# Eight staging places for w3, 1e-9 added as a tile, and a first stage in new orders on five engines

### Which function is being tuned?

```python
q_s = exp(q - max(q, -1));  q_s = q_s / (sum(q_s, -1) + 1e-09)
k_s = exp(k - max(k, 2));   k_s = k_s / (sum(k_s, 2) + 1e-09)
kv  = einsum('bhsd,bhse->bhde', k_s, v)
x   = einsum('bhsd,bhde->bhse', q_s, kv)          # then tokens x 512
x   = ((x @ w1) * (x @ w2) @ w3) @ w_out          # d_ff = 1024
p   = probs / (probs.sum(-1) + 1e-09)
out = sum over e of p[:, e] * (max(x @ ew1[e], 0) @ ew2[e])
```

### Which lines change?

- w3 gets eight staging places instead of two, so no load of w3 waits for a place. They lie in memory that the mixture uses later, and loads and sums of the mixture wait for the splits of w3 instead.
- The 1e-9 of the attention's denominators is a tile, set once, and is added with a tensor_tensor instruction instead of one with a scalar operand.
- GpSimd rounds three of four pieces of w_out, four of eight of w3 (and subtracts one), and most forms of x for the first three blocks, with some of their low parts and differences. VectorE copies four of the eight pieces of W.
- The order of the first stage is new on all five queues: loads, ScalarE, VectorE, GpSimd and TensorE. The three banks shared by transposed queries and x go round in a written order. The first mixture products start between the last attention products, and the fixed order reaches to the fourth mixture unit.

The diff, cut to its core:

```diff
-    w3_stage = [stage, at("w3_stage1", [P, 1024], F32, ACC + 32768)]
+    W3_PLACE = [None, ACC + 32768, UF, UF + 4096, UF + 8192, UF + 12288, SUMS, SNAP]
+    w3_stage = [stage] + [at(f"w3_stage{m}", [P, 1024], F32, W3_PLACE[m]) for m in range(1, KF)]
+    eps = at("eps", [P, TT * H], F32, SM + 576)
...
+        W3_HI_ACT, W3_HI_POOL = (0, 4, 5, 6), (1, 2, 3, 7)
+        W3_LO_DVE, W3_LO_POOL = (0, 1, 2, 4, 5, 6, 7), (3,)
+        WOUT_HI_ACT, WOUT_HI_POOL = (2,), (0, 1, 3)
+        W_COPY_ACT, W_COPY_DVE = (1, 2, 3, 4), (0, 5, 6, 7)
...
             def w3_piece(m):
-                if m >= 2:
-                    sp.wait_ge(w3t_split, m - 1)
-                sp.dma_start(w3_stage[m % 2][:], moe_w3t[m]).then_inc(w3_in[m % 2], 16)
+                sp.dma_start(w3_stage[m][:], moe_w3t[m]).then_inc(w3_in[m], 16)
...
             w_out(0)
+            w3_piece(0)
             w_out(1)
             w_out(2)
+            w_out(3)
             w3_piece(1)
-            w_out(3)
             w3_piece(2)
+            queries(0)
             keys(0)
...
+            def w3t_part_hi(m):
+                pool.wait_ge(w3_in[m], 16)
+                if m >= 2:
+                    pool.wait_ge(w_ready, m - 1)
+                nc.gpsimd.tensor_scalar(w3t[HI][:, m % 2].rearrange("p c n -> p (c n)"), w3_stage[m][:], 1.0, 0.0,
+                                        ALU.mult, ALU.add).then_inc(w3t_hi_pool, 1)
...
+            def w_out_hi(j):
+                pool.wait_ge(wout_in[j], 16)
+                nc.gpsimd.tensor_scalar(wout[HI][:, 2 * j:2 * j + 2, :], wout_raw[:, 2 * j:2 * j + 2, :], 1.0, 0.0,
+                                        ALU.mult, ALU.add).then_inc(wout_hi_pool, 1)
+
+            def form_hi(u, form):
+
+                pb = u % NPB
+                if form not in PLACE:
+                    pool.wait_ge(t_raw[pb][form - T1], u // NPB + 1)
+                else:
+                    x_for_form(pool, pb, form)
+                nc.gpsimd.tensor_scalar(xf[pb][:, form, HI], of_form(pb, form), 1.0, 0.0, ALU.mult, ALU.add).then_inc(f_hi[pb][form], 1)
+
+            w_out_hi(0)
+            w_out_hi(1)
+            w_out_hi(3)
+            w3t_part_hi(1)
+            w3t_part_hi(2)
             mix_rows(0)
             query_shift(0)
+            w3t_part_hi(3)
+            w3t_part_lo(3)
+            query_shift(1)
             query_norm(0)
...
+            query_norm(2)
+            weight_form(0, A22)
+            weight_form(0, A11)
...
+            form_hi(0, B21)
+            form_hi(0, B11)
...
                 dve.wait_ge(qchain, 2 * i + 1)
-                nc.vector.tensor_scalar_add(qsum[i % 2][:], qsum[i % 2][:], EPS).then_inc(qchain, 1)
+                dve.wait_ge(eps_set, 1)
+                nc.vector.tensor_tensor(qsum[i % 2][:], qsum[i % 2][:], eps[:], ALU.add).then_inc(qchain, 1)
...
                 dve.wait_ge(k_exp, b + 1)
-                nc.vector.tensor_scalar_add(rden[b % 2][:], dens[b % 2][:], EPS).then_inc(den_added, 1)
+                dve.wait_ge(eps_set, 1)
+                nc.vector.tensor_tensor(rden[b % 2][:], dens[b % 2][:], eps[:, 0:PAIRS], ALU.add).then_inc(den_added, 1)
...
-            w_part(0, 0, 3)
-            w_part(1, 0, 2)
-            w_part(0, 3, 4)
-            w_part(1, 2, 4)
+            w_part(0, 0, 4)
+            w_part(1, 0, 4)
             w_part(2, 0, 4)
-            w_part(3, 0, 4)
-            key_transpose(0, 0, 2)
-            w_part(4, 0, 1)
...
-            mix_a11(0)
-            attend(4, 0)
-            mix_a12(0)
+            key_transpose(3, 4, 5)
+            mix_a11(0)
+            kv(3, 0, 4)
+            attend(3, 0)
+            query_transpose(3, 2, 3)
+            mix_s1(0)
...
-            for n in range(3, NM):
+            for n in range(4, NM):
                 mix_slot(n)
```

More of the change, by code:

```diff
@@ L128, in attention_then_two_mixtures @@
         q_in = [sem(f"q_in{i}") for i in range(3)]
-        w3_in = [sem(f"w3_in{i}") for i in range(2)]
+        w3_in = [sem(f"w3_in{m}") for m in range(KF)]
         wout_in = [sem(f"wout_in{j}") for j in range(KF // 2)]
@@ L182, in attention_then_two_mixtures, with count_in, w3t_hi, w3t_split @@
         block = ctx.enter_context(nc.Block())
+        W3_HI_ACT, W3_HI_POOL = (0, 4, 5, 6), (1, 2, 3, 7)
+        W3_LO_DVE, W3_LO_POOL = (0, 1, 2, 4, 5, 6, 7), (3,)
+        WOUT_HI_ACT, WOUT_HI_POOL = (2,), (0, 1, 3)
+        W_COPY_ACT, W_COPY_DVE = (1, 2, 3, 4), (0, 5, 6, 7)
+        MADE_FIRST, MADE_SECOND = (A22, A11, A12, S3, S1, S4, S2), (A12, A11, S1, S2, S3, A22, S4)
+        RING_ORDER = (
[6 rows of a table added]
+        )
+        def count_in(order, piece, semaphore):
+            return semaphore, order.index(piece) + 1
+        def w3t_hi(m):
+            return count_in(W3_HI_POOL, m, w3t_hi_pool) if m in W3_HI_POOL else count_in(W3_HI_ACT, m, w3t_hi_act)
+        def w3t_split(m):
+            return count_in(W3_LO_POOL, m, w3t_lo_pool) if m in W3_LO_POOL else count_in(W3_LO_DVE, m, w3t_lo_dve)
+        def wout_hi(j):
+            return count_in(WOUT_HI_POOL, j, wout_hi_pool) if j in WOUT_HI_POOL else count_in(WOUT_HI_ACT, j, wout_hi_act)
+        def w_copied(m):
+            return count_in(W_COPY_DVE, m, w_copied_dve) if m in W_COPY_DVE else count_in(W_COPY_ACT, m, w_copied_act)
         def kx_evicted(n):
@@ L189, in ring_released @@
         def ring_released(n):
-            i, r = n // (2 * PAIRS), n % (2 * PAIRS)
-            return (qt_copied, PAIRS * i + r + 1) if r < PAIRS else (x_copied, PAIRS * i + r - PAIRS + 1)
+            kind, i, c = RING_ORDER[n]
+            return (qt_copied if kind == "q" else x_copied), PAIRS * i + c + 1
         def query_bank(i, c):
-            return RING[(2 * PAIRS * i + c) % 3]
+            return RING[RING_ORDER.index(("q", i, c)) % 3]
         def x_bank(i, c):
-            return RING[(2 * PAIRS * i + PAIRS + c) % 3]
+            return RING[RING_ORDER.index(("x", i, c)) % 3]
         def spans(i):
@@ L280, in mix_piece @@
                 if m == 0:
-                    sp.wait_ge(w3t_split, KF - 1)
+                    sp.wait_ge(*w3t_split(0))
                 else:
                     sp.wait_ge(form_ready[A22], m)
+                    if m <= 2:
+                        sp.wait_ge(form_ready[A11], m)
+                        sp.wait_ge(form_ready[A12], m)
+                        sp.wait_ge(pool_sum, 4 * m)
                 sp.dma_start(stage[:], moe_w12[m]).then_inc(u1_in, 16)
+            w_out(0)
             w3_piece(0)
-            w_out(0)
             w_out(1)
             w_out(2)
+            w_out(3)
             w3_piece(1)
-            w_out(3)
             w3_piece(2)
+            queries(0)
             keys(0)
             w3_piece(3)
-            queries(0)
+            queries(1)
+            queries(2)
             w3_piece(4)
-            values(0)
[L298 to L305, removed]
+            w3_piece(7)
+            w3_piece(6)
+            sp.dma_start(pr[:], probs).then_inc(probs_in, 16)
+            w3_piece(5)
+            keys(1)
+            values(1)
+            values(0)
+            mix_piece(0)
+            queries(3)
             keys(2)
-            queries(3)
-            mix_piece(0)
             values(2)
+            queries(4)
+            mix_piece(1)
             keys(3)
-            queries(4)
             values(3)
             queries(5)
-            for m in range(1, KF):
+            for m in range(2, KF):
                 mix_piece(m)
@@ new lines, in weight_sum @@
+            def weight_sum(m, i):
+                at_sum = m * 4 + SUM_ORDER.index(i)
+                pool.wait_ge(u1_in, (m + 1) * 16)
+                if m == 0 and i == 0:
+                    pool.wait_ge(*w3t_split(6))
+                if 1 <= m <= 2:
+                    pool.wait_ge(form_ready[(S1, S2, S3, S4)[i]], m)
+                if i == 0:
+                    nc.gpsimd.tensor_tensor(sums[:, 0], rA21, rA22, ALU.add).then_inc(pool_sum, 1)
+                elif i == 2:
+                    nc.gpsimd.tensor_tensor(sums[:, 2], rA11, rA21, ALU.subtract).then_inc(pool_sum, 1)
+                elif i == 1:
+                    pool.wait_ge(pool_sum, at_sum)
+                    nc.gpsimd.tensor_tensor(sums[:, 1], sums[:, 0], rA11, ALU.subtract).then_inc(pool_sum, 1)
+                else:
+                    pool.wait_ge(pool_sum, at_sum)
+                    nc.gpsimd.tensor_tensor(sums[:, 3], rA12, sums[:, 1], ALU.subtract).then_inc(pool_sum, 1)
@@ L368, in _, with made_before @@
+            def weight_sums(m):
+                for i in SUM_ORDER:
+                    weight_sum(m, i)
             MADE = (A11, S2, A12, S1, S3, A22, S4)
+            def made_before(m, form):
+                order = MADE_FIRST if m == 0 else MADE_SECOND if m == 1 else MADE
+                return m * 7 + order.index(form)
             def weight_form(m, form):
                 pool.wait_ge(u1_in, (m + 1) * 16)
+                if form in SUM_OF:
```

(389 more changed lines are left out.)

165 lines of the change are left out of this document (64 added, 101 removed), and 6 rows, old and new, of the table RING_ORDER.

### Where does the old version spend its time?

One profiled execution on the slowest core, in us unless ns is written; L12 is line 12 of the kernel. 1 busy time (PEld: TensorE's weight loads), 2 busy tenths in 40 slices (PEclk: granted clock), 3 DMA queues, 4 the chain that ended last, 5 costly groups with the idle time before them and its releaser, 6 DMA issues.

```text
span 1125.5 us, 16828 instructions
## 1 busy us (share of the span) xinstructions
PE 1113.3 (99%) x6160; PEld 1020.3 (91%) x6160; DVE 700.1 (62%) x1084; ACT 318.5 (28%) x641; POOL 395.7 (35%) x510
## 2 busy tenths in 40 slices
PE   8999999999999999999999999999999999999998
PEld 7877999999999999988999889998899998899987
DVE  6779676676779875555555555555555555555555
ACT  5788621212124332112221112221122211222111
POOL 1591633334355562313234132341323422234210
PEclk9999999999999999999999999999999999999999
DMA  7840000000000101001001010010100101001012
GB/s 292 317 160 1 20 20 1 20 20 19 20 20 1 56 4 35 26 13 38 19 19 37 0 38 19 19 37 0 37 19 19 38 0 37 19 19 38 1 57 112
DMA packets 12606, 46.78 MB, mean 42 GB/s; under 512 B 1552, under 2 KB 1552, under 8 KB 11536
## 3 DMA queue, kind: packets, MB, share of 16 engines
q1 hardware_dynamic: 12560, 46.18, 11.7%
HBM read 41.46 MB, written 4.72 MB: 41 GB/s over the span
## 4 chain that ended last, share of the span: by engine, by line
PE 95%; DVE 3%; POOL 1%; ACT 0%; issue 0%; DMA 0%; SPq 0%; DVEq 0%; ACTq 0%
PE bank L1203 31%; PE bank L1205 31%; PE bank L1204 31%; PE bank L1247 1%; PE bank L1273 1%; POOL qb L342 1%; PE bank L1260 1%; DVE qsum L848 0%; DMA wout_raw<-in_moe_w_out 0%; PE bank L1232 0%; DVE whole L961 0%; DVE xf L891 0%; POOL qb L349 0%; DVE kneg L826 0%; DVE w3t_lo L812 0%
## 5 line engine op out<-in xcount | busy, mean ns | idle before, releaser
L1203 PE MATMUL bank<-xf,uf 128*128 128x384 f32 x966 | 324.2, 336 | 2.5 <-DVE bank L912 0.8
L1205 PE MATMUL bank<-xf,uf 128*128 128x384 f32 x966 | 323.4, 335 | 0.0
L1204 PE MATMUL bank<-xf,uf 128*128 128x384 f32 x966 | 323.1, 334 | 0.0
L1023 DVE SCALAR_TENSOR_TENSOR acc<-bank,pg,acc 128x512 f32<-128x512 f32 x270 | 202.8, 751 | 168.9 <-PE bank L1205 168.9
L612 ACT ACTIVATE hT<-bank 128x384 fp32r<-128x384 f32 x192 | 94.1, 490 | 497.7 <-DVE bank L994 426.8
L1205 PE MATMUL bank<-u,hT 128*128 128x512 f32 x576 | 225.1, 391 | 0.0
L1204 PE MATMUL bank<-u,hT 128*128 128x512 f32 x576 | 224.9, 391 | 0.0
L1203 PE MATMUL bank<-u,hT 128*128 128x512 f32 x576 | 224.0, 389 | 0.0
L1203 PEld LDWEIGHTS bank<-xf,uf 128*128 128x128 f32 x966 | 181.4, 188 | 7.2 <-issue 3.1
L1204 PEld LDWEIGHTS bank<-xf,uf 128*128 128x128 f32 x966 | 181.4, 188 | 1.9
L1205 PEld LDWEIGHTS bank<-xf,uf 128*128 128x128 f32 x966 | 181.3, 188 | 0.0
(11 more groups left out here) (107 smaller groups left out, 1188.8 us busy)
## 6 DMA issues: line engine op xcount, KB each, us to landing
stage<-in_exp_w SPq DMA_DIRECT2D x16, 512.0 KB, 3.3
u_raw<-in_exp_w SPq DMA_DIRECT2D x15, 512.0 KB, 3.3
kT<-in_k SPq DMA_DIRECT2D x4, 1152.0 KB, 8.9
qb<-in_q SPq DMA_DIRECT2D x6, 768.0 KB, 7.3
out<-acc SPq DMA_DIRECT2D x18, 256.0 KB, 2.0
vb<-in_v SPq DMA_DIRECT2D x4, 1024.0 KB, 5.8
stage<-in_moe_w SPq DMA_DIRECT2D x8, 512.0 KB, 3.3
stage<-in_moe_w3t SPq DMA_DIRECT2D x4, 512.0 KB, 3.2
```

The source lines that it names most:

```text
L1023: nc.vector.scalar_tensor_tensor(acc[:, tile, :], O_BANK[t % TT], scale, acc[:, tile, :], ALU.mult, ALU.add).then_inc(acc_added, 1)
L1203: nc.tensor.matmul(ps, w_hi_, x_hi_, start=start, stop=False, skip_group_check=onto)
L1204: nc.tensor.matmul(ps, w_hi_, x_lo_, start=False, stop=False, skip_group_check=onto)
L1205: return nc.tensor.matmul(ps, w_lo_, x_hi_, start=False, stop=stop, skip_group_check=onto)
```

### How long did it take before?

| | before |
|---|---|
| time, median of 3 runs | 1127.8 us (1127.54 to 1127.94) |
| span of the profiled execution | 1125.5 us |
| TensorE matmuls busy | 1113.3 us, 99% |
| VectorE busy | 700.1 us, 62% |
| ScalarE busy | 318.5 us, 28% |
| GpSimd busy | 395.7 us, 35% |
| granted TensorE clock | full in all 40 slices |

### Faster or slower?

Change in run time: +0.91%.

The changed kernel takes 1137.72 us (median of 4 runs, 1136.93 to 1138.47) against 1127.67 us before (median of 4 runs, 1127.27 to 1127.94): the ratio is 1.0091, 95% interval 1.0079 to 1.0103, so it is slower by 10.05 us, where 4 us less were forecast. The profiled execution took 1136.93 us and spans 1135.1 us.

What follows compares the result with a forecast made beforehand. TensorE was taken to bound the kernel, its work unchanged. Of 5.1 us idle seen about 4 return, plus 1 hidden, less 1 for new waits: 4 us less, 1123.8 us, between 1119.5 and 1129.

Steps and rivals of the forecast that it cites:

- moving splits from the full VectorE and ScalarE to the nearly idle GpSimd: First stage, 80 to 120 us: VectorE and ScalarE 87 to 94% busy, GpSimd nearly idle in the second half; moving splits evens this.
- The 1 us set aside for new waits: First stage: 1 us taken back from the gain for new waits on GpSimd.
- The additions of 1e-9: On VectorE, 6.3 and 3.0 us; as tile additions expected near the shortest such small instructions, freeing several us.
- The idle time to be won: TensorE, first stage: 5.1 us seen, 1 to 3 us more estimated behind short gaps, at most about 7 us.
- The wait for w3 at 20 us: TensorE gap of 1.1 us waiting for the low part of w3; eight staging places should close it.
- the start came no earlier: Kernel start: a GpSimd rounding of about 1.6 us now leads to the first product, so no earlier start.
- Two readings behind it: VectorE and ScalarE 87 to 94% busy, 80 to 120 us; GpSimd rounding of 1024 numbers about 1.6 us, from 405 ns for 256.
- The other side: First mixture products: GpSimd falls behind in fixed order, TensorE stands some 7 us longer, 1131 us; slower by over 0.2%: 0.17.

### Why was the prediction wrong?

**Main cause.** The change gave GpSimd work that reads SBUF while VectorE runs subtractions with two inputs from SBUF (the low parts: a tile less its rounded part), and the two engines hold each other up there. With every GpSimd instruction of the first stage turned into memsets, which write and read nothing ("GpSimd only writing" below), and all orders, waits and other engines kept, the changed kernel took 1119.65 us instead of 1137.72: 18.1 us of its time go with the collision. GpSimd was also somewhat lighter in that run (busy 93.8 us up to 140 us, against 110.7 us), and what this alone gave was not separated. The kernel before treated alike went only from 1127.55 to 1126.86 us. So the new arrangement would have won 7.2 us, and the collision took more than twice that. And with twelve unused GpSimd subtractions put into GpSimd's idle time the kernel before took 1152.7 us, with memsets in the same place 1128.31 us: GpSimd's reads cost, its being busy does not.

**The step that failed** was that moving splits from the full VectorE and ScalarE to the nearly idle GpSimd evens out their load. It treated the engines' busy times as independent. In the changed kernel VectorE's low parts of x went from a mean of 1053 and 972 ns (two groups) to 1759 and 1821 ns; with GpSimd only writing they took 946 and 949 ns, and low parts of w3 1224 ns instead of 2580. For these three groups, against the run with GpSimd only writing, that is 11 x 0.81 + 5 x 0.87 + 6 x 1.36 = 21.4 us of VectorE's time up to 140 us, while its instructions became fewer (112 against 121 before). VectorE was busy 19.90 of the 20 us from 80 to 100 us, and TensorE idled 4.7 us in that stretch. The 1 us set aside for new waits was for waits on GpSimd; the long waits that came were for VectorE.

**The additions of 1e-9.** The prediction expected them near the shortest of such small instructions as a tile, and several us freed. They still cost 7.2 us instead of 9.3 us: the tile is a second SBUF input, and one of four numbers lasted 2.71 us beside a query shift and held TensorE up for 2.12 us. Beside memsets alone the ten took 1.6 us. The mean of 1566 ns for four numbers in the kernel before was a sign of the same collision, though that form reads only one tile: two of the four lasted 2.72 and 2.73 us beside query shifts, and the mean fell to 208 ns with GpSimd only writing. So the form of the addition was not the remedy. One of the two, in the kernel before:

```profile
24.87 2.77 POOL L342 TENSOR_TENSOR qb<-qb,qmax 128x1536 f32<-128x1536 f32 x1 [4.58 <-DVE qmax L840]
...
24.94 2.72 DVE L858 TENSOR_SCALAR rden<-dens 128x4 f32<-128x4 f32 x1
```

On instructions with two SBUF inputs the Trainium skill, "SBUF — State Buffer", section "Who interferes with whom", says: "A DVE instruction with two SBUF inputs contends with a GpSimd instruction that reads SBUF, not with one that only writes it". The runs agree: a 768-element subtraction took 2.90 to 3.09 us beside GpSimd subtractions and 0.95 to 0.96 us beside memsets.

**What was right.** The idle time to be won was real: the prediction put it at 5.1 us to be seen and at most about 7 us in all, and 7.2 us came when GpSimd only wrote in both kernels. The wait for w3 at 20 us did go, and the start came no earlier, as the prediction said: the first product of W began at 8.99 us against 8.67, and its other three quarters each waited 0.3 us for the low part of w_out. Two readings behind it were off, without weight in the sum: ScalarE was 84 and 92% busy from 80 to 120 us, not 87% at least, and a GpSimd rounding of 1024 numbers, put at 1.6 us from one of 256, took 1.05 us at its shortest.

**The other side.** The prediction's way to a slower kernel had GpSimd falling behind in its fixed order, and TensorE standing some 7 us longer at the first mixture products. That gave 1131 us against the 1137.72 measured. Its sign and place were right, not its engine: at the longest wait, 3.32 us at 97.4 us, the missing piece was a low part made by VectorE, stretched beside GpSimd's normalisation.

**A second loss.** Behind that wait the granted clock stood at 0.50, which is 1.2 GHz, from 101 to 104 us, and products started every 0.32 us instead of 0.175. From 100 to 120 us the mean of 0.91 is about 1.8 us of work lost (0.09 x 20), and TensorE's busy time grew by as much, from 1113.3 to 1115.1 us.

**What stays open.** Taking all splits of x, w3 and w_out off GpSimd gave back 5.5 of the 18.1 us, to 1132.25 us. The low parts of w3 were still stretched there, to a mean of 2115 ns, by GpSimd's query instructions that the new order puts beside them. Counting all of VectorE's subtractions and additions with SBUF inputs up to 140 us against their means with GpSimd only writing, about 15 us of stretching were left, of about 32 us in the changed kernel (estimates). Of the eight runs without those splits, the three at full mean clock took 1130.1 to 1131.5 us and the three at 0.995 took 1133.0 to 1134.9 us. How much of the remaining 12.6 us is the stretching, the clock, and the fuller ScalarE and VectorE was not separated. Neither the tile nor the staging places were run alone.

### What carries over to other kernels?

Before work goes from VectorE to GpSimd, look at what will run on VectorE at that time: in this kernel subtractions with two SBUF inputs and GpSimd instructions that read SBUF hardly overlapped (0.95 and 2.37 us alone, about 3 us for the pair), so such a move may save nothing and can cost. A tiny instruction with a mean far above its shortest run is a sign of such a collision; find what ran on the other engine when it ended. A schedule made from durations measured alone has to be checked against the durations in its own trace.

### What did the runs show of the hardware?

The collision is close to one for one: a subtraction of 1024 numbers on GpSimd took at least 2.37 us and one of 768 on VectorE 0.95 us, and side by side in the kernel before both took about 3 us each, in turn: a little less than the sum of 3.32 us. Reductions of one SBUF tile and instructions with a PSUM and an SBUF operand were not stretched: reductions took 1744 ns against 1750, products with a PSUM operand 0.55 us in both kernels. But one tile alone does not protect: in the kernel before an addition of a scalar operand to one tile of four numbers took up to 2.73 us beside a GpSimd query shift, and 0.11 us at its shortest. GpSimd's instructions grew too: its roundings of 768 numbers took 0.83 to 1.54 us in the changed kernel.

Idle time of TensorE can cost twice, once itself and once by the clock after it. Twelve unused GpSimd subtractions, put into the kernel before, cost 25.3 us: TensorE was idle 18.4 us longer (30.6 us against 12.2), and busy 6.5 us longer with the same matmuls (1119.8 us against 1113.3), while its granted clock was 0.86, 0.62 and 0.91 in the three stretches of 20 us from 80 us on.

The form of a small instruction still matters beside writes: with GpSimd only writing, each of the six additions of 24 numbers took 183 to 184 ns as a tile, and with a scalar operand 178 to 1409 ns (mean 484); the longest lasted as long as a memset of 1536 numbers (1.39 us) and ended with it.
